# Two halves of a pair of heads in one iteration of the attention stage

## What was changed

The steps are taken in pairs k (n = 2k and 2k+1). Scores of both halves come first, then logits and transpositions of both halves of the pair before, then state products and outputs of one half and the other. The twelve score blocks of a pair lie in five places: four blocks of each head in a bank of its own, two of the first head in a third bank, and two of the second head in free columns of the banks of states and outputs; so masking takes five instructions a pair instead of four. Logits lie beside the transposed tokens in one bank and are copied out with them; GpSimd adds them up over the pairs in SBUF instead of PSUM. In a step's outputs the products of masked scores now come before those of the states. The first sort of gates and all four early transpositions of gathered rows come behind the last tokens, and the table of slots is computed in slot 1 instead of slot 0.

```diff
...
         qsT = sb("qsT", [P, 2, CW], stack=early)
-        am = sb("am", [P, 2, NCH, 2, P], stack=early)
+        am = sb("am", [P, 2 * NCH, 2, P], stack=early)
         st = sb("st", [P, 4, NCH, P], stack=early)
...
         ps = ctx.enter_context(nc.psum_tensor("ps", [P, 8, 512], F32))
-        BA, BR, BU, BO, BL, BX = 0, 3, 4, 5, 6, 7
+        BA, BR, BU, BO, BX = 0, 3, 4, 5, 7
         R_POS, R_CNT, R_ID, R_GATE = 192, 240, 256, 264
...
-        def scores_bank(n, hh):
-            return BA + (2 * n + hh) % 3
+        def scores_at(z, hh):
+            if z < 4:
+                return ps[:, BA + hh, z * P:(z + 1) * P]
+            if hh == 0:
+                return ps[:, BA + 2, (z - 4) * P:(z - 3) * P]
+            return ps[:, (BU, BO + 1)[z - 4], CW:CW + P]
+
+        def out_bank(n):
+            return BO + 1 - n % 2
+
+        def token_bank(n):
+            return BX - 2 * (n % 2)
...
                 if n >= 4:
-                    sp.wait_ge(s_sco, n - 3)
+                    sp.wait_ge(s_sco, 2 * ((n - 4) // 2) + 1 + n % 2)
                     sp.wait_ge(s_qs, n - 3)
...
-            for n in range(NH):
-                decayed_queries(n)
-                if n in (4, 6):
-                    padding(n // 2 - 2)
-                if n == 12:
+            def logit_sums(n):
+                _, pair, half = step_of(n)
+                pool.wait_ge(s_xo, n + 1)
+                if pair == 0:
+                    if n >= NH // B:
+                        pool.wait_ge(s_ltt, 1)
+                    pool.tensor_copy(lgT[:, half, :], stage[0:96, n % 4, CW:CW + P]).then_inc(s_lg, 1)
+                else:
+                    pool.wait_ge(s_lg, n - 1)
+                    pool.tensor_tensor(lgT[:, half, :], lgT[:, half, :], stage[0:96, n % 4, CW:CW + P], ALU.add)\
+                        .then_inc(s_lg, 1)
+
+            decayed_queries(0)
+            decayed_queries(1)
+            for k in range(NH // 2):
+                if k == 2 * NH // B // 2 - 2:
                     token_parts(0)
-                if n == 13:
+                if k >= 1:
+                    logit_sums(2 * k - 2)
+                    logit_sums(2 * k - 1)
+                if k in (2, 3):
+                    padding(k - 2)
+                if k == NH // 2 - 2:
                     stored_rows(0)
                     gather(0)
-                    sorted_gate_parts(0)
                     gather(1)
                     gather(2)
-                if n == 14:
+                    decayed_queries(2 * k + 2)
                     gather(3)
+                    decayed_queries(2 * k + 3)
+                    sorted_gate_parts(0)
+                elif k < NH // 2 - 2:
+                    decayed_queries(2 * k + 2)
+                    decayed_queries(2 * k + 3)
             gather(4)
             gather(5)
+            logit_sums(NH - 2)
+            logit_sums(NH - 1)
             token_parts(1)
...
                     act.wait_ge(s_xt, n - 1)
-                act.activation(xT[:, n % 2, :], ps[:, BO, 0:CW], ACTF.Copy).then_inc(s_xe, 1)
+                act.activation(xT[:, n % 2, :], ps[:, out_bank(n), 0:CW], ACTF.Copy).then_inc(s_xe, 1)
...
                     act.wait_ge(s_xd[n % 4], 16 * (n // 4))
-                act.activation(xo[:, n % 4, :], ps[:, BX, 0:CW], ACTF.Copy).then_inc(s_xo, 1)
+                    act.wait_ge(s_lg, n - 3)
+                act.activation(stage[:, n % 4, :], ps[:, token_bank(n), :], ACTF.Copy).then_inc(s_xo, 1)
...
             decayed_keys(0)
-            for t in range(0, NH + 2):
-                if t == 1:
-                    pair_powers(1, range(3, 7))
-                if t + 1 < NH:
-                    decayed_keys(t + 1)
-                if 0 <= t - 1 < NH:
-                    feature_rows(t - 1)
-                if t == NH:
-                    sorted_hi(2)
-                    sorted_hi(3)
-                if 0 <= t - 2 < NH:
-                    token_rows(t - 2)
-                    store_rows(t - 2)
-                if t == 11:
+            decayed_keys(1)
+            pair_powers(1, range(3, 7))
+            for k in range(NH // 2):
+                if k >= 1:
+                    for n in (2 * k - 2, 2 * k - 1):
+                        token_rows(n)
+                        store_rows(n)
+                if k == 5:
                     exponentials(0)
-                if t == NH - 1:
-                    sorted_hi(0)
-                    sorted_hi(1)
-                    w_hi_part(0, 0, 0, 0)
+                for n in (2 * k, 2 * k + 1):
+                    feature_rows(n)
+                    if n + 2 < NH:
+                        decayed_keys(n + 2)
+            for n in (NH - 2, NH - 1):
+                token_rows(n)
+                store_rows(n)
+            w_hi_part(0, 0, 0, 0)
+            for t in range(4):
+                sorted_hi(t)
             w_hi_part(0, 0, 0, 1)
...
-            def masked_scores(n):
-                m, pair = n % 2, step_of(n)[1]
-                dve.wait_ge(s_sco, n + 1)
-                if n >= 2:
-                    dve.wait_ge(s_o, n - 1)
-                if n < 8 and n % 2 == 0:
+            def masked_scores(k):
+                pair = k % NPAIR
+                dve.wait_ge(s_sco, 2 * k + 1)
+                if k >= 1:
+                    dve.wait_ge(s_o, 2 * k)
+                if k < NPAIR:
                     mask_ready(dve, pair)
-                for hh in range(2):
-                    dve.tensor_tensor(am[:, m, :, hh, :], ps[:, scores_bank(n, hh), 0:CW].rearrange("p (c i) -> p c i", c=NCH),
-                                      mask[:, 2 * pair + hh:2 * pair + hh + 1, :].to_broadcast([P, NCH, P]), ALU.mult)\
+                for hh, chunks in ((0, (0, 4)), (1, (4, 5)), (1, (5, 6)), (1, (0, 4)), (0, (4, 6))):
+                    if chunks == (4, 5):
+                        dve.wait_ge(s_sco, 2 * k + 2)
+                    z, width = chunks[0], chunks[1] - chunks[0]
+                    first = scores_at(z, hh)
+                    fresh = bass.AP(first.tensor, first.offset, [first.ap[0], [P, width], [1, P]])
+                    dve.tensor_tensor(am[:, z:z + width, hh, :], fresh,
+                                      mask[:, 2 * pair + hh:2 * pair + hh + 1, :].to_broadcast([P, width, P]), ALU.mult)\
                        .then_inc(s_am, 1)
...
                     dve.wait_ge(s_stc, states_before(n) + c + 1)
-
-            def logit_rows(b):
-                dve.wait_ge(s_lg, (b + 1) * NH // B)
-                dve.tensor_copy(lgT[:, :, :], ps[0:96, BL, 2 * b * P:(2 * b + 2) * P]
-                                .rearrange("p (q i) -> p q i", i=P)).then_inc(s_lt, 1)
...
-            for t in range(NH):
-                masked_scores(t)
-                if t == NH - 1:
-                    gated_rows(0)
-                    gated_rows(1)
-                states(t)
-                if t == 8:
-                    token_biases()
-                if t == 9:
-                    logit_rows(0)
-                if t == 10:
-                    expert_choice(0)
-                if t == 11:
-                    positions(0)
+            for k in range(NH // 2):
+                if k == 6:
                     lanes(0)
-                if t == 12:
+                masked_scores(k)
+                states(2 * k)
+                if k == 6:
                     token_ids(0)
                     gates(0)
+                states(2 * k + 1)
+                if k == 3:
+                    token_biases()
+                if k == 4:
+                    expert_choice(0)
+                if k == 5:
+                    positions(0)
+                if k == 6:
                     expert_slots(0)
                     first_experts()
-                if t == 14:
-                    sorted_gates(0)
+            sorted_gates(0)
+            gated_rows(0)
+            gated_rows(1)
...
+            gated_rows(2)
             sorted_lo(0)
+            gated_rows(3)
             sorted_lo(1)
-            gated_rows(2)
-            gated_rows(3)
             w_lo_part(0, 0, 0)
...
             sorted_lo(3)
-            logit_rows(1)
             gated_rows(4)
...
                 for j in range(J1):
-                    if index == 1 and j < NTB:
-                        gated_rows(NTB + j)
+                    if index == 1 and j < NTB - 2:
+                        gated_rows(NTB + 2 + j)
+                    if index == 1 and j == NTB - 2:
+                        all_slots()
...
                     if index == 0 and j == 7:
-                        all_slots()
                         sorted_gates(1)
+                        gated_rows(NTB)
+                        gated_rows(NTB + 1)
                     if index == 1 and 1 <= j <= NTB:
...
             keep_warm(2, BU)
-            keep_warm(8)
+            keep_warm(1, BO)
+            keep_warm(7)
             def scores(n):
-                m = n % 2
```

(113 more changed lines are left out.)

## The computation

```python
# q, k, v: (2, 8, 768, 64); x: (1536, 512)
intra = einsum('bhij,bhjd->bhid', (q_b @ k_b^T) * Dmask, v_b)
inter = einsum('bhid,bhde->bhie', q_b * lam_pow, kv_state)
out[b] = intra + inter
kv_state = lam_block * kv_state + (k_b * rev_pow)^T @ v_b
...
logits = x @ w_gate + modality_bias[modality_id]
e_idx = argmax(logits, axis=1); gate_w = softmax(logits)[e_idx]
out[mask] = gate_w[mask] * (relu(x[mask] @ w1[e]) @ w2[e])     # for each expert e
...
h = x @ w_in                                                   # (1536, 2048)
return (h * clip(h + 3, 0, 6) / 6) @ w_out
```

## Baseline

| what | value |
|---|---|
| median of 3 runs | 488.22 us (487.96 to 488.43) |
| the profiled execution, its time | 488.99 us |
| its span | 487.2 us |
| granted TensorE clock, mean | 0.999 |
| TensorE matmul busy | 473.2 us (97%) |
| VectorE busy | 251.1 us (52%) |
| ScalarE busy | 204.9 us (42%) |
| GpSimd busy | 51.7 us (11%) |
| share of TensorE in the chain that ended last | 84% |

### One profiled run, no edit

One profiled execution on the slowest core, in us unless ns is written; L12 is line 12 of the kernel. 1 busy time (PEld: TensorE's weight loads), 2 busy tenths in 40 slices (PEclk: granted clock), 3 DMA queues, 4 the chain that ended last, 5 costly groups with the idle time before them and its releaser, 6 DMA issues.

```text
span 487.2 us, 7865 instructions
## 1 busy us (share of the span) xinstructions
PE 473.2 (97%) x2927; PEld 407.6 (84%) x2928; DVE 251.1 (52%) x442; ACT 204.9 (42%) x340; POOL 51.7 (11%) x66
## 2 busy tenths in 40 slices
PE   7999989999999999999999999999999999999994
PEld 4877779998999999998888888888888888888883
DVE  6459777768455344545444444544444545444441
ACT  7445464434444433434344444434434544333431
POOL 2543620060000000000000001100000030000003
PEclk9999999999999999999999999999999999999999
DMA  7999899266224243242222233432222243300002
GB/s 230 309 326 300 263 265 321 89 194 194 87 90 170 86 147 113 97 162 87 87 86 87 86 111 120 175 114 87 87 86 88 86 172 120 125 16 1 1 0 86
DMA packets 46405, 65.22 MB, mean 134 GB/s; under 512 B 2721, under 2 KB 30498, under 8 KB 46370
## 3 DMA queue, kind: packets, MB, share of 16 engines
q1 hardware_dynamic: 37906, 54.92, 33.8%
q0 software_dynamic: 1920, 6.29, 3.9%
q10 hardware_dynamic: 6544, 3.54, 2.4%
HBM read 58.06 MB, written 6.29 MB: 132 GB/s over the span
## 4 chain that ended last, share of the span: by engine, by line
PE 84%; DVE 3%; POOL 1%; issue 1%; ACT 1%; ACTq 0%; POOLq 0%; DVEq 0%
PE ps L1133 14%; PE ps L1165 14%; PE ps L1167 14%; PE ps L1135 14%; PE ps L1134 13%; PE ps L1166 13%; PE ps L1101 1%; DVE w_lo L862 0%; DVE x_lo L869 0%; PE ps L1093 0%; PE ps L1000 0%; PE ps L1031 0%; DVE x_lo L876 0%; POOL rows L430 0%; PE ps L1027 0%
## 5 line engine op out<-in xcount | busy, mean ns | idle before, releaser
L862 DVE TENSOR_TENSOR w_lo<-w_raw,w_hi 128x1024 fp32r<-128x1024 f32 x80 | 94.5, 1222 | 63.6 <-ACT w_hi L526 63.5
L1133 PE MATMUL ps<-x_hi,w_hi 128*128 128x512 f32 (+2 forms) x320 | 120.4, 376 | 0.0
L1135 PE MATMUL ps<-x_hi,w_lo 128*128 128x512 f32 (+2 forms) x320 | 119.2, 372 | 0.0
L1134 PE MATMUL ps<-x_lo,w_hi 128*128 128x512 f32 (+2 forms) x320 | 118.7, 371 | 0.0
L526 ACT ACTIVATE w_hi<-w_raw 128x1024 fp32r<-128x1024 f32 x80 | 80.5, 1052 | 51.4 <-PE ps L1167 50.9
L955 DVE SCALAR_TENSOR_TENSOR stage<-stage,ps 128x512 f32<-128x512 f32 x48 | 33.0, 687 | 101.2 <-ACT stage L619 100.2
L619 ACT ACTIVATE stage<-ps,half 128x512 f32<-128x512 f32 x48 | 33.1, 689 | 117.6 <-PE ps L1135 117.6
L1165 PE MATMUL ps<-w_hi,h_hi 128*128 128x512 f32 x192 | 75.9, 395 | 0.0
L1167 PE MATMUL ps<-w_hi,h_lo 128*128 128x512 f32 x192 | 75.4, 393 | 0.0
L1166 PE MATMUL ps<-w_lo,h_hi 128*128 128x512 f32 x192 | 74.7, 389 | 0.0
L1135 PEld LDWEIGHTS ps<-x_hi,w_lo 128*128 128x128 f32 x320 | 60.0, 188 | 8.3
(11 more groups left out here) (141 smaller groups left out, 446.9 us busy)
## 6 DMA issues: line engine op xcount, KB each, us to landing
w_raw<-in_moe_w SPq DMA_DIRECT2D x32, 512.0 KB, 4.3
w_raw<-in_moe_w_in SPq DMA_DIRECT2D x24, 512.0 KB, 3.4
w_raw<-in_moe_w_out SPq DMA_DIRECT2D x24, 512.0 KB, 4.8
qk_in<-in_qk SPq DMA_DIRECT2D x16, 384.0 KB, 5.2
kv_in<-in_kv SPq DMA_DIRECT2D x15, 384.0 KB, 5.5
x_scratch<-stage ACTq DMA_DIRECT2D x16, 192.0 KB, 5.0
kv_in<-in_kv ACTq DMA_DIRECT2D x1, 384.0 KB, 3.9
mask<-powers SPq DMA_DIRECT2D x6, 64.0 KB, 5.0
```

The lines of the kernel that those rows point to most:

```text
L862: dve.tensor_tensor(w_lo[p % 2][:, part, :], w_raw[p % 4][:, part, :], w_hi[p % 2][:, part, :].bitcast(F32), ALU.subtract).then_inc(s_wlo, 1)
L1133: pe.matmul(bank_out, sh_, mh_, start=(z == 0), stop=False)
L1134: pe.matmul(bank_out, sh_, ml_, start=False, stop=False)
L1135: ins = pe.matmul(bank_out, sl_, mh_, start=False, stop=(z == len(pairs) - 1))
```

## A guess before measuring

The prediction took TensorE to bound the kernel in the first 70 us, where the change acts. Its terms, -4 + 1 + 1 + 1.4 - 1 = -1.6 us, made 486.6 us, with a range of 483.6 to 490.0 us.

## Measured

Change in run time: +1.5%.

The changed kernel takes 495.93 us (median of 5 runs, 494.83 to 496.88) against 488.22 us before (5 runs, 487.96 to 489.69). The ratio is 1.0149, with a 95% interval of 1.0126 to 1.0172: slower by 7.7 us, where 486.6 us had been forecast.

What follows compares the result with a forecast made beforehand.

Steps and rivals of the forecast that it cites:

- Fewer switches of shape: TensorE, attention stage: joined halves share switches between matmul shapes, about 0.10 us each; 0.5 us a pair, 4 us gained over eight pairs.
- DMA, 1 us lost: Attention stage: DMA engines 99% occupied, and the second half's queries and keys needed half a period earlier; about 1 us lost.
- The floor of 6.1 us a pair: Attention stage: two halves move 1.97 MB at 321 GB/s, so a pair can't fall below about 6.1 us.
- Masking waits of about 1 us around pairs 5 and 6: Masking within one iteration: VectorE's routing chains stand between scores and products around pairs 5 and 6; about 1 us lost.
- The tail, 1.4 us lost net: Behind the last tokens: serial tail grows by about 4 us, some 2.6 us leave the stages before; 1.4 us lost.
- Slot table, 1 us gained: Slot table moves from the end of slot 0, where TensorE lost 1.2 us, into slot 1; about 1 us gained.
- The strongest slower way, 491 us: Masking makes TensorE wait at every pair and the tail grows by 6 us: 491 us; slower overall had chance 0.26.

## Afterwards

### Why the prediction was wrong

The change was forecast to take 1.6 us off; it added 7.7 us. The main cause is two stretches in which the new order leaves TensorE waiting, each followed by some microseconds at half the clock. One is a 2.79 us wait in the fifth pair of steps (pair 4), where VectorE was held by an unbroken run of GpSimd work, two memsets at its head, and masked the scores late; the products behind it then took 2.2 us longer. The other is the chain of sorting, gating, splitting and transposing that now stands behind the last tokens, with 4.17 us of waits, and 2.85 us lost to the clock in slot 0 behind them. Moving the memsets one pair earlier took the kernel from 495.93 to 492.38 us, filling the waits of the tail with products of zeros took it to 492.54 us, and both together to 488.81 us, where the kernel before has 488.48 us (ratio 1.0006, 0.9993 to 1.002).

The steps of the forecast, one by one:

- **Fewer switches of shape, 0.5 us a pair, 4 us in all.** Here the switches were sized about right and the sum wrong. A pair's scores take 1.54 to 1.65 us instead of 2 x 0.87, its logits 0.57 instead of 0.70, its transpositions 0.80 instead of 0.95: 0.4 to 0.5 us saved. The forecast had read one switch as 0.10 us, from the last four outputs ahead of the logits (0.32 us where other four outputs took 0.22). The Trainium skill, page TensorEngine Tiling (Array Packing), section Key Properties, says that a change of the tiling mode drains the engine; the 0.10 us agrees with that. But an undisturbed pair shrank only from 6.68 to 6.54 us, because its outputs grew from 2.62 to 2.87 us. The products that use the states now follow the state products of the same step within a microsecond, where a whole step lay between them before: the outputs of a first half take 1.43 us (30.80 to 32.23), of which the eight products that use the states take 0.77 us; in pair 6, where other products stood ahead of them, they took 0.44 us (58.04 to 58.48). In pairs 3, 5 and 6 the next state products began 0.15 to 0.20 us after VectorE had finished the states (32.08 to 32.23, 50.89 to 51.04, 58.28 to 58.48), which the program has them wait for. That this wait takes back the gain is read from the timelines and was not tried. With the sort behind the last tokens in both, the last logits began at 62.2 us with the halves joined and apart alike: by then the joined halves had gained nothing, net of waits of 0.73 us for masks in pair 6, 0.41 us for queries and 0.3 us for DMA.
- **DMA, 1 us lost.** No new wait of this kind in the changed kernel. With the memsets moved, one of 1.55 us for queries and keys came up; with both causes mended, those waits came to 0.3 us. So the term is of the right kind, and its size varies. The floor of 6.1 us a pair that the forecast took from 321 GB/s is none: the changed kernel moved 377 GB/s from 30 to 40 us.
- **Masking waits of about 1 us around pairs 5 and 6, behind expert choice, positions and lanes.** What was named came out about right: no wait in pair 5 and 0.72 us in pair 6. The step failed by what it put at nothing, and by the most of all steps: pair 4, where the router's token biases stand ahead of the masks and which cost 2.79 us of waiting and 2.2 us of halved clock. Their first instruction, on 12 values a partition, had already been held in the kernel before: it took 0.88 us there and ended at 37.77 us, beside a GpSimd instruction that ended at 37.73 us; that was overlooked. In the changed kernel GpSimd had 3.6 us of unbroken work left when that instruction began, and it took 3.58 us. Without the memsets it took 0.17 us. The Trainium skill, page SBUF — State Buffer, section Who interferes with whom, says that a VectorE instruction in a mode with two ports and GpSimd exclude each other from a shared port pair, the later one blocking fully, and that a `tensor_scalar` can enter that mode when its operands meet the conditions; the 3.58 and 0.17 us agree with that, and whether the instruction was in that mode no run here shows.
- **The tail, 1.4 us lost net.** The direction was right, the size too small. From the last outputs to slot 0 it took some 4.5 us before (65.6 to 70.11) and 9.65 us after (67.19 to 76.84), a growth of 5.1 us where 4 us had been forecast. What was left out is the clock: it fell in the waits, and the first twelve products of slot 0 took 81.01 - 76.84 = 4.17 us instead of 2.37. With the moved tail alone, on the kernel before, slot 0 came 2.16 us later, its first twelve products took 3.61 us, and the kernel 2.8 us more.
- **The clock was not in the sum at all.** It cost 2.2 us in pair 4 (6.28 against 4.05 us for the same products) and most of the 3.4 us that the zeros gave back in the tail.
- **Slot table, 1 us gained.** The wait of 1.19 us at the end of slot 0 is gone, as forecast; the move was not tried alone. From the first product of slot 0 to the last instruction, the kernel with both causes mended takes 415.3 us where the kernel before takes 417.1. So it comes out level although its slot 0 starts 1.47 us later (71.58 against 70.11).
- **The strongest slower way, 491 us,** had TensorE wait for masks at every pair and the tail grow by 6 us. The tail's growth came near that; after the start the masks were late in two pairs only, and by 2.79 us in one of them. It priced the waits alone and not the clock behind them.

### What to carry to other kernels

Before VectorE work is put on the critical path, look at what GpSimd does at that time: a VectorE instruction that takes much longer than its size explains and ends with a GpSimd instruction may be held by it, as here, and its duration in an old profile isn't its price in a new order. A saving on the bounding engine counts only if the engine's next operand is ready that much earlier; here 0.4 to 0.5 us saved on a pair left 0.14 us. And a new wait on TensorE is priced with the clock behind it: here the two long waits were followed by a loss of 2.2 and 2.85 us more, and in another run, behind the same wait in pair 4, of 1.4 us.

### What the runs showed of the hardware that was not expected

- VectorE did not get in between GpSimd instructions that followed each other: the router's first instruction, which began at 33.53 us, stayed held across two memsets and two multiplications until 37.11 us, 0.02 us after GpSimd's last one ended.
- A VectorE multiplication with two SBUF inputs was lengthened as well: it took 0.26 us in the changed kernel and 1.11 us with the memsets moved (35.03 to 36.14 us), beside a GpSimd multiplication from 35.02 to 36.02 us.
- In the wait of pair 4 the granted clock fell from 1.00 to 0.50 (2.4 to 1.2 GHz) between 38.5 and 39 us, after TensorE had stood still since 36.9 us, and was back at 1.00 only at 45.5 us, some 5.8 us after the products had begun again. What such a wait costs varies: in the run with zeros in the tail, after the same wait of 2.79 us, the clock fell only near 40 us, a microsecond after the products had begun again, was back between 43 and 43.5 us, and the products took 5.41 us instead of 6.28.
